# V's block means from a second load by VectorE and GpSimd instead of TensorE, K loaded by head pair, TensorE's tiles aligned

### Which function is being tuned?

```python
k_sum = k.reshape(B, H, nb, block, D).max(axis=3)       # block = 32, nb = 24
v_sum = v.reshape(B, H, nb, block, D).mean(axis=3)
scores_l = scale * np.matmul(q, k.transpose(0, 1, 3, 2))
mask_l = np.abs(pos[:, None] - pos[None, :]) < window   # window = 16
scores_s = scale * np.einsum('bhsd,bhnd->bhsn', q, k_sum) + np.log(block)
scores_all = np.concatenate([np.where(mask_l, scores_l, -1e9), scores_s], axis=-1)
a = np.exp(scores_all - np.max(scores_all, axis=-1, keepdims=True))
a = a / (np.sum(a, axis=-1, keepdims=True) + 1e-09)
attn = np.matmul(a, np.concatenate([v, v_sum], axis=2))
x = attn.transpose(0, 2, 1, 3).reshape(B * S, H * D)    # 1536 tokens of 512
x = moe(x)                                             # one of 8 experts for each token, 512-1024-512
out = (sigmoid(x @ w_gate) * (x @ w_val)) @ w_out       # 512-1536-512
```

### What was edited?

V is loaded a second time, a 32-row block on each partition (`v_blk`, 96 blocks for each half of the heads). VectorE reduces it for batch 0; GpSimd adds it up by halves for batch 1, behind its last key layout. SyncE then spreads the means into V's tiles by DMA. V's rows for tiles 1 to 5 are loaded by 18 transfers instead of 20, which stand behind the spread in SyncE's order. K is loaded by head pair and parted by VectorE (batch 0) or GpSimd (batch 1). The memsets of `q_t` and `k_all`'s pads move to GpSimd, most constants behind the first batch, and TensorE's tiles start at multiples of 512 or 2,048 B. The core of the diff (the same `align` argument stands at the other tiles that TensorE reads; `VG` is 96, `V_REST` is 18):

```diff
--- before.py
+++ after.py
...
-        def sb(name, shape, dt=F32, scope=ctx):
-            return scope.enter_context(nc.sbuf_tensor(name, shape, dt))
+        LINE = 512
+        PAGE = 2048
+
+        def sb(name, shape, dt=F32, scope=ctx, align=32):
+            return scope.enter_context(nc.sbuf_tensor(name, shape, dt, align_bytes=align))
...
+        stage = [[sb(f"stage_{w}{i}", [P, 512], align=PAGE) for w in "gvo"] for i in range(2)]
+        w_hi = [[sb(f"w_hi_{w}{i}", [P, 512], F32R, align=PAGE) for w in "gvo"] for i in range(2)]
+        w_lo = [[sb(f"w_lo_{w}{i}", [P, 512], F32R, align=PAGE) for w in "gvo"] for i in range(2)]
...
+        v_blk = [sb(f"v_blk{i}", [VG, SPAN, D], F32, att, LINE) for i in range(2)]
+        k_raw = sb("k_raw", [P, HP, TB // 2, 2, 2, D], F32, att, LINE)
+        k_in = sb("k_in", [P, HP, TB // 2, 2, 2, D], F32, att, LINE)
+        v_first = sb("v_first", [P, NT, HP, D], F32, att, LINE)
+        v_mid = sb("v_mid", [P, NT, HP, 2 * D], F32, att, LINE)
...
-            def load_k(b):
-                for i in range(TB // 2):
-                    rows = slice(i * 2 * P, (i + 1) * 2 * P)
-                    sp.dma_start(k_raw[:, i, :, :, :].rearrange("p h two d -> p h (two d)"),
-                                 k[b, :, rows, :].rearrange("h (p two) d -> p h (two d)", two=2)).then_inc(k_loaded[i], 16)
-
-            def load_v(b, tiles):
...
+            def load_k(b, hp):
+                for h in range(2):
+                    sp.dma_start(k_raw[:, hp, :, h, :, :].rearrange("p i two d -> p i (two d)"),
+                                 k[b, 2 * hp + h, :, :].rearrange("(i p two) d -> p i (two d)", p=P, two=2))\
+                        .then_inc(k_loaded[hp], 16)
+
+            def load_blocks(b, i):
+                sp.dma_start(v_blk[i][:, :, :].rearrange("p s d -> p (s d)"),
+                             v[b, i * HP:(i + 1) * HP, :, :].rearrange("h (n s) d -> (h n) (s d)", s=SPAN)).then_inc(blk_loaded[i], 16)
+
+            def load_v(n, parts, signal):
+                b, t = divmod(n, TB)
+                k0 = t * P - WINDOW
+
+                for i, (dst, row0, eo, lo, hi) in enumerate(((v_first[:, n, :, :], 0, 0, k0, k0 + P),
+                                                             (v_mid[:, n, :, 0:D], 0, 0, k0 + P, k0 + LOC),
+                                                             (v_mid[:, n, :, D:2 * D], KE, 1, k0, k0 + KM),
+                                                             (v_last[:, n, :, :], 0, 1, k0 + KM, k0 + LOC))):
+                    row0 -= lo
+                    lo, hi = max(lo, 0), min(hi, S)
+                    if i in parts:
+                        sp.dma_start(dst[row0 + lo:row0 + hi, :, :], v_eo[b, eo, lo:hi, :, :]).then_inc(signal, 16)
+
+            def load_v_rest(b):
+                n0 = b * TB
+                for dst, eo, row, tiles in ((v_first[:, n0 + 1:n0 + TB, :, :], 0, P - WINDOW, TB - 1),
+                                            (v_mid[0:SE, n0 + 1:n0 + TB - 1, :, 0:D], 0, 2 * P - WINDOW, TB - 2),
+                                            (v_mid[KE:P, n0 + 1:n0 + TB, :, D:2 * D], 1, P - WINDOW, TB - 1),
+                                            (v_last[0:SO, n0 + 1:n0 + TB - 1, :, :], 1, P + KM - WINDOW, TB - 2)):
+                    for a in range(HP):
+                        src = v_eo[b, eo, row:row + tiles * P, a, :].rearrange("(t p) d -> p t d", p=P)
+                        sp.dma_start(dst[:, :, a, :], src[0:dst.shape[0], :, :]).then_inc(v_loaded[b], 16)
+                load_v(n0 + TB - 1, (1, 3), v_loaded[b])
...
+            def spread(b, i):
+                sp.wait_ge(v_meant[i], b + 1)
+                n0 = b * TB
+                for hh in range(HP):
+                    hp, e = divmod(i * HP + hh, 2)
+                    dst = v_last[SO:SO + NSUM, n0:n0 + TB, hp, :] if e else v_mid[SE:SE + NSUM, n0:n0 + TB, hp, 0:D]
+                    sp.dma_start(dst, bc_mid(v_mean[i][hh * NSUM:(hh + 1) * NSUM, :], TB)).then_inc(v_spread[b][i], 16)
 
             load_q(0)
-            load_k(0)
-
-            sp.wait_ge(v_zeroed, 3)
-            load_v(0, range(TB))
+            for hp in range(HP):
+                load_k(0, hp)
+            for i in range(2):
+                load_blocks(0, i)
+
+            sp.wait_ge(v_zeroed, 5)
+            load_v(0, range(4), v_first_loaded)
             load_q(1)
+            spread(0, 0)
+            spread(0, 1)
+            load_v_rest(0)
             sp.dma_start(wgo[:, :, 0:E], w_gate.rearrange("(k p) e -> p k e", p=P)).then_inc(gates_loaded, 16)
             sp.dma_start(wgo[:, :, E:2 * E], w_out_gate.rearrange("(k p) e -> p k e", p=P)).then_inc(gates_loaded, 16)
 
             sp.wait_ge(q_turned, 1)
             load_q(2)
-
-            sp.wait_ge(k_parted, TB // 2)
-            load_k(1)
+            sp.wait_ge(k_parted, HP)
+            for hp in range(HP):
+                load_k(1, hp)
             sp.wait_ge(q_turned, 2)
             load_q(3)
-            sp.wait_ge(v_zeroed, 3 * B)
-            load_v(1, range(TB // 2))
+            for i in range(2):
+                load_blocks(1, i)
+            sp.wait_ge(v_zeroed, 6)
+            load_v(TB, range(4), v_loaded[1])
+            load_v_rest(1)
             sp.wait_ge(q_turned, 3)
             load_q(4)
...
                 sp.wait_ge(x_ready, n + 1)
                 sp.dma_start(x_dram[n * P:(n + 1) * P, :], x_tile[n % 2][:, :]).then_inc(x_stored[n % 2], 16)
+                if n == 3:
+                    for i in range(2):
+                        spread(1, i)
...
+                pool.memset(q_t[i][:, :, :], 0.0).then_inc(pads_made, 1)
+                pool.memset(k_all[:, :, i * TB, 0:WINDOW], 0.0).then_inc(pads_made, 1)
+                pool.memset(k_all[:, :, i * TB + TB - 1, LOC - WINDOW:LOC], 0.0).then_inc(pads_made, 1)
...
+            def part_k(hp):
+                pool.wait_ge(k_loaded[hp], 64)
+
+                pool.wait_ge(kt_turned, HP)
+                pool.tensor_copy(k_in[:, hp, :, :, :, :].rearrange("p i two h d -> p i h two d"), k_raw[:, hp, :, :, :, :])\
+                    .then_inc(k_parted, 1)
+
+            def sum_blocks(i, done):
+                pool.wait_ge(blk_loaded[i], 32)
+                half = SPAN // 2
+                while half:
+                    total = v_sum[i][:, :].rearrange("p (o d) -> p o d", o=1) if half == 1 else v_blk[i][:, 0:half, :]
+                    done += 1
+                    pool.tensor_tensor(total, v_blk[i][:, 0:half, :], v_blk[i][:, half:2 * half, :], ALU.add).then_inc(blk_step, 1)
+                    pool.wait_ge(blk_step, done)
+                    half //= 2
+                pool.tensor_scalar(v_mean[i][:, :], v_sum[i][:, :], 1.0 / SPAN, None, ALU.mult).then_inc(v_meant[i], 1)
+                return done
...
             for m in range(HP):
                 lay_out(m)
-            spread(0, HP)
-            for m in range(HP, B * HP - 1):
+            for hp in range(HP):
+                part_k(hp)
+            pool.memset(v_mid[:, TB:2 * TB, :, :], 0.0).then_inc(v_zeroed, 1)
+            constants()
+            for m in range(HP, B * HP):
                 lay_out(m)
-            spread(1, B * HP - 1)
-            lay_out(B * HP - 1)
+
+            for i in range(2):
+                pool.wait_ge(v_spread[0][i], 16 * HP)
+            sum_blocks(1, sum_blocks(0, 0))
...
-            def part_k(b, i):
-                act.wait_ge(k_loaded[i], 16 * (b + 1))
-                copy(k_in[:, i, :, :, :], k_raw[:, i, :, :, :].rearrange("p h two d -> p two h d")).then_inc(k_parted, 1)
...
-            def vsum_copy(b):
...
+                pe.wait_ge(k_parted, m + 1)
...
+                pe.wait_ge(k_parted, HP + hp + 1)
...
-            def sum_v(b):
...
-            pe.wait_ge(kt_copied, 2 * HP)
-            pe.wait_ge(consts_made, 1)
-            sum_v(0)
             turn_q(1, 1, 16)
-            pe.wait_ge(vsum_copied, 2)
+            pe.wait_ge(v_first_loaded, 64)
+            pe.wait_ge(v_spread[0][0], 16 * HP)
             outputs(0, 0, 0, 0)
...
-                        if c == 4 and place is not None:
-
-                            pe.wait_ge(vsum_spread, 2 * n + 2)
+                        if c == 2 and place == 0:
+                            pe.wait_ge(v_spread[0][1], 16 * HP)
+                        if c == 4 and place == 0:
+                            pe.wait_ge(v_loaded[0], 16 * V_REST)
+                        if c == 4 and place == TB - 1:
+                            pe.wait_ge(v_loaded[1], 16 * (V_REST + 4))
+                            for i in range(2):
+                                pe.wait_ge(v_spread[1][i], 16 * HP)
...
-            pe.wait_ge(k_parted, TB)
             tile(1, 1, place=1, units=K_UNITS[1])
             tile(2, 0, place=2, units=K_UNITS[2])
 
-            pe.wait_ge(kt_copied, 2 * HP + K_UNITS[2][4] + 1)
-            sum_v(1)
-            pe.wait_ge(vsum_copied, 2 * B)
```

(160 more changed lines are left out.)

42 lines of the change are left out of this document (4 added, 38 removed).

### What does the profiler show before the change?

One profiled execution on the slowest core, in us unless ns is written; L12 is line 12 of the kernel. 1 busy time (PEld: TensorE's weight loads), 2 busy tenths in 40 slices (PEclk: granted clock), 3 DMA queues, 4 the chain that ended last, 5 costly groups with the idle time before them and its releaser, 6 DMA issues.

```text
span 662.7 us, 9896 instructions
## 1 busy us (share of the span) xinstructions
PE 607.6 (92%) x3104; PEld 499.4 (75%) x3105; DVE 298.0 (45%) x679; ACT 258.8 (39%) x559; POOL 48.8 (7%) x105
## 2 busy tenths in 40 slices
PE   3889999981879999999949999999999999999997
PEld 3487699971668888888737888888888888888885
DVE  6355366657632732552214434344434343433332
ACT  5376377741523522442204333343334333433321
POOL 4120200000111111111110000000000000000000
PEclk9999999995889999999978999999999999999999
DMA  7764022212761451011036432323433333433301
GB/s 188 168 155 131 22 65 63 63 49 84 252 251 45 151 183 47 32 42 47 32 98 213 126 94 77 94 82 103 141 94 95 95 96 95 159 95 95 96 16 63
DMA packets 90697, 67.87 MB, mean 102 GB/s; under 512 B 32112, under 2 KB 75120, under 8 KB 90672
## 3 DMA queue, kind: packets, MB, share of 16 engines
q1 hardware_dynamic: 86704, 57.32, 29.7%
q0 software_dynamic: 2240, 7.08, 3.1%
q10 hardware_dynamic: 1728, 3.15, 1.3%
HBM read 58.10 MB, written 9.70 MB: 102 GB/s over the span
## 4 chain that ended last, share of the span: by engine, by line
PE 85%; DMA 5%; ACT 4%; DVE 4%; issue 2%; SPq 0%; DVEq 0%; POOLq 0%
PE bank L1076 10%; PE bank L1075 10%; PE bank L1077 10%; PE bank L1088 5%; PE bank L1086 5%; PE bank L1087 5%; PE bank L1025 4%; PE bank L845 4%; PE bank L1027 4%; PE bank L1026 4%; PE bank L1006 3%; PE bank L1004 3%; PE bank L1005 3%; PE bank L853 2%; PE bank L1013 2%; ACT probs L582 2%
## 5 line engine op out<-in xcount | busy, mean ns | idle before, releaser
L1391 DVE TENSOR_TENSOR hid<-bank,sig 128x512 f32<-128x512 f32 x36 | 24.9, 692 | 143.9 <-PE bank L1077 143.9
L1075 PE MATMUL bank<-x_hi,w_hi_g 128*128 128x512 f32 x144 | 58.1, 403 | 0.9 <-DVE x_lo L1384 0.9
L1076 PE MATMUL bank<-x_lo,w_hi_g 128*128 128x512 f32 x144 | 57.7, 401 | 0.0
L1077 PE MATMUL bank<-x_hi,w_lo_g 128*128 128x512 f32 x144 | 57.7, 400 | 0.0
L1076 PE MATMUL bank<-x_lo,w_hi_v 128*128 128x512 f32 x144 | 57.1, 396 | 0.0
L1088 PE MATMUL bank<-w_hi_o,hid_lo 128*128 128x512 f32 x144 | 57.0, 396 | 0.0
L1086 PE MATMUL bank<-w_hi_o,hid_hi 128*128 128x512 f32 x144 | 57.0, 396 | 0.0
L1087 PE MATMUL bank<-w_lo_o,hid_hi 128*128 128x512 f32 x144 | 56.9, 395 | 0.0
L1077 PE MATMUL bank<-x_hi,w_lo_v 128*128 128x512 f32 x144 | 56.8, 394 | 0.0
L1075 PE MATMUL bank<-x_hi,w_hi_v 128*128 128x512 f32 x144 | 56.6, 393 | 0.0
L582 ACT ACTIVATE probs<-probs,neg_max 128x184 f32<-128x184 f32 x96 | 42.2, 439 | 28.4 <-DVE neg_max L1180 28.1
(11 more groups left out here) (192 smaller groups left out, 1184.3 us busy)
## 6 DMA issues: line engine op xcount, KB each, us to landing
stage_g<-in_moe_w_gate_dram SPq DMA_DIRECT2D x36, 256.0 KB, 3.4
stage_v<-in_moe_w_val_dram SPq DMA_DIRECT2D x36, 256.0 KB, 3.8
stage_o<-in_moe_w_out_dram SPq DMA_DIRECT2D x36, 256.0 KB, 2.7
w_raw<-in_moe_w_dram SPq DMA_DIRECT2D x6, 1024.0 KB, 5.0
w_raw<-in_moe_w_dram SPq DMA_DIRECT2D x3, 2048.0 KB, 9.2
q_in<-in_q_dram SPq DMA_DIRECT2D x12, 256.0 KB, 3.3
k_raw<-in_k_dram SPq DMA_DIRECT2D x6, 512.0 KB, 6.0
x_tokens<-x_tile SPq DMA_DIRECT2D x12, 256.0 KB, 2.2
```

Source lines behind the costliest of these rows:

```text
L1075: pe.matmul(bank[w][:, :], w_hi[u][w][:, cols], x2_hi[:, tg, kk, :], start=(kk == 0), stop=False)
L1076: pe.matmul(bank[w][:, :], w_hi[u][w][:, cols], x2_lo[:, tg, kk, :], start=False, stop=False)
L1077: last = pe.matmul(bank[w][:, :], w_lo[u][w][:, cols], x2_hi[:, tg, kk, :], start=False, stop=(kk == KD - 1))
```

### What were the times without the change?

| | |
| --- | --- |
| median of 3 runs | 665.33 us |
| profiled execution, its time and its span | 664.47 us, 662.7 us |
| busy share of the span: TensorE, VectorE, ScalarE, GpSimd | 92%, 45%, 39%, 7% |
| chain that ended last: TensorE, transfers, ScalarE, VectorE | 85%, 5%, 4%, 4% |
| TensorE busy in 22 to 30 us, 40 to 60, 60 to 80, 110 to 130 | 8.00, 18.50, 17.83, 20.00 us |
| granted TensorE clock from 0 to 130 us | 1.00 |
| granted TensorE clock in 130 to 165, 165 to 300, 300 to 380 us, then to 663 | 0.73, 0.97, 0.91, 1.00 |
| VectorE's block maximum of K, 128x768 (`sum_keys`) | 0.95 us each |
| one matmul of 512 columns (lines 1075 to 1077, 1086 to 1088) | 393 to 403 ns |

### What was predicted before the run?

TensorE was taken to bound the kernel nearly throughout, busy 92% of the span. Terms -10.6 - 2 + 5.5 + 4 gave about -3 us, earlier keys perhaps 1 to 2 us more: likeliest 660.5 us, range 650 to 668.

### Did it help?

Run time went up by 1.2%.

The changed kernel is slower: 672.59 us (median of 4 runs, 671.9 to 674.45) against 664.56 us for the kernel before, 1.0122 times as long (95% interval 1.0089 to 1.0155). The profiled execution took 671.9 us, its span is 670.1 us; before they were 664.47 and 662.7 us. The forecast was 660.5 us, range 650 to 668.

A forecast was written before the change was run, and what follows sets the result against it.

The forecast's parts named there:

- TensorE's sums leave the chain: Attention, second batch: TensorE's matmuls summing V, with the wait for the copied sums, go from the chain, saving 10.6 us.
- ScalarE's copies of K leave the first tile: First tile of queries: three of ScalarE's K copies, 1.06 us each, go, saving about 2 us.
- The first tile of queries waits for the gate weights: Start of attention: gate weights issued behind both means and V's loads start the first tile at 36 to 37 us, losing 5.5 us.
- SyncE holds back tile 6's queries until GpSimd's sums for the second batch are done: Later attention: tile 6's queries wait for some 7 us of GpSimd additions; 4 us of stall allowed.
- I expect nothing of the alignment: TensorE's tiles: alignment gains nothing, as matmuls of 512 columns took 393 to 403 ns whichever tiles they read.
- The way to a slower kernel that the prediction named: SyncE's queue starts the first tile near 42 us, GpSimd's sums hold tile 4 by 8 us: 669 us; any slower 0.18.

The follow-up runs named there:

- the reordered kernels: The changed kernel with transfers issued in another order, five versions: 666.31, 665.67, 658.01, 652.71 and 651.75 us.
- both reorderings: The changed kernel with V's other rows and gate weights issued ahead of batch 0's means, and tile 6's queries ahead of batch 1's means: 658.01 us.

### Why was the prediction wrong?

**The outcome and its main cause.** Batch 0's tiles of 128 queries are called tiles 0 to 5 here, and a tile's time runs from one of VectorE's writes of `x_tile` to the next. The kernel became 8 us slower (664.6 to 672.6 us). The alignment alone, put into the kernel before, gained 10.4 us (654.2 us), so the rest of the change lost 18.4 us. The main cause of that loss is the order of SyncE's queue, in which transfers that TensorE needs at once stand behind transfers that it needs later and behind waits for the means. With the same transfers and the same arithmetic, only issued in another order, the kernel took 652.7 us, 19.9 us less. That is only 1.5 us faster than the kernel before with the alignment alone, timed separately: with most of the queue's loss gone, moving V's sums off TensorE is worth little here. Of those two profiles, the one without the sums on TensorE gains 8.2 us at tile 3 (10.4 against 18.6 us) and 1.6 us at tile 1, but ends tile 0 5.5 us later (45.65 against 40.17 us) and loses 4.1 us at tile 4 (13.1 against 9.0 us) and 1.2 us at tile 5. Its queue is not free of waits either: TensorE still waits 13.2 us for the first means.

**TensorE's sums leave the chain: right for the second batch.** The prediction took 10.6 us for it; tile 3, which had them in the kernel before, went from 18.61 to 8.81 us, 9.8 us less.

**ScalarE's copies of K leave the first tile: not shown.** The prediction took 2 us for it. From its first turned probabilities behind the sums or the wait to its mark, tile 0 took 8.6 us before (32.85 to 41.43 us) and 10.1 us after (43.48 to 53.62 us), part of it at half the clock, so a gain of 2 us can't be read off it. Tile 1, which the term didn't name, went from 10.40 to 8.95 us.

**The first tile of queries waits for the gate weights: right mechanism, mis-sized.** The prediction put its start at 36 to 37 us, behind SyncE's issues of V's means, V's rows and then the gate weights, and took 5.5 us for it; it started at 43.48 us and ended 12.2 us later than before. The issues were sized well: 24 of them, gate weights included, took 14.6 us (27.47 to 42.03 us), against 15 us for 26. The part that failed was the second mean, taken as ready at 19 to 20 us and ready at 27.4 us. VectorE's reductions of 2,048 elements took 3.63 and 3.58 us, not 2.5, and they began at 18.40 us, behind the first scores, with two copies and the fourth scores between them. The clock, which the prediction left out, added to it: it was 0.50 of full speed from 43 to 48 us, and four matmuls of scores took 1.44 us at 44.17 us and 0.79 us at 49.76 us. TensorE's program waits for the gate weights ahead of tile 0, although it first reads them in tile 1; a later place for that wait was not tried.

**SyncE holds back tile 6's queries until GpSimd's sums for the second batch are done: right mechanism, mis-sized.** The prediction allowed 4 us. GpSimd took 5.9 us and 5.9 us to the two means (85.96 to 91.88 us and 91.95 to 97.81 us), not 7 us in all, and four more issues stood behind them, ahead of the queries; TensorE waited 9.4 us and tile 4 took 10.6 us longer than before. With those queries issued ahead of the transfers that spread the means, tile 4 took 8.67 us and the kernel 665.7 us.

**Tile 2: missed.** The 22 loads of V's rows for batch 1 stood ahead of tile 4's queries and tile 0's store, and tile 2 took 17.23 us instead of 12.30 us. These loads waited in turn for GpSimd, which copied K and then cleared `v_mid` until 55.95 us; SyncE issued nothing from 51.53 to 55.98 us. With the first means' and tile 6's transfers in the better order, tile 2 took 18.5 us, and with the 22 loads moved behind tile 5's queries as well 12.3 us. The prediction had looked for such queueing only at the first tile and at tile 4.

**"I expect nothing of the alignment": wrong.** The argument was that matmuls of 512 columns took 393 to 403 ns whichever tiles they read. Those were all the gated layer's, whose weight tiles, by the declarations, all lie at the same distance from a multiple of 512 B, so the comparison could not show an effect of it. The expert layer's matmuls of the same shape had a median of 389 ns in the kernel before; their means of 395 to 408 ns hid it, raised by instructions of up to 793 ns. With the alignment alone the gated layer's went from 394 to 389 ns and that layer gained 8.4 us of the kernel's 10.4 us.

**The sum.** The prediction's terms were -10.6 us for the sums, -2 us for the copies, +5.5 us for the first tile and +4 us for tile 4. Measured are -9.8 us at tile 3, -1.5 us at tile 1 in place of the copies' term, +12.2 and +10.6 us, with +4.9 us for tile 2 and -8.3 us for the gated layer, which had no term. The way to a slower kernel that the prediction named, the first tile near 42 us and a hold of 8 us at tile 4, is what happened, to which it gave at most the 0.18 for any slower kernel. That its 669 us for this case lies near 672.6 us is in part luck, as it left out both tile 2 and the gated layer.

### What carries over to other kernels?

Work taken off the busiest engine is paid for in the queue that must then carry its data: walk an in-order queue of issues with each transfer's need time beside it, and keep a transfer that waits for a computed value behind all that is due sooner. Moving a block of loads to a better place moves part of the wait with it: with batch 1's 22 loads of V's rows issued later, tile 2 took 6.2 us less, but tiles 3 and 4 took 1.6 and 4.4 us more, and the kernel gained 5.3 us. So fewer issues may be worth as much as a better order; no run here tried it. To ask whether an operand's place matters, compare the same shape in two stages whose tiles lie differently, by the median and not by the mean.

### What did the runs show of the hardware?

- **Alignment of TensorE's operands.** A 128x512 matmul in float32r had a median of 394 ns in the gated layer before and 389 ns with the tiles at multiples of 512 and 2,048 B; from one product of gate and value to the next it was 8.43 us (294.9 / 35) and then 8.19 us (286.6 / 35). The alignment alone, in the kernel before, gave the same 389 ns and took the kernel from 664.6 to 654.2 us. By the order and sizes of the declarations, the gated layer's weight tiles began 3,424 B, and whole multiples of 2,048 B more, behind the first tile declared, no multiple of 64, while that layer's other operands and the experts' tiles, at 389 ns already, began at multiples of 64 B but not of 512 B. That points to the weight tiles' odd multiple of 32 B; it wasn't tried apart.
- **Issues took longer while more transfers were under way.** Four issues of V's rows took 2.23 us at 30.76 us in the changed kernel, and 6.67 us at 12.70 us with V's rows and the gate weights issued ahead of the means. A spread of one head's means took 0.78 us to issue nearly everywhere.
- **A long wait costs twice.** The 14.76 us wait was followed by 5 us at 0.50 of full clock, and the 9.38 us one by 4 us at 0.60.
- **A small VectorE operation ended only when GpSimd's did.** VectorE's 128x8 addition (`row_eps`) at the end of tile 0 took 0.17 us in the kernel before. In four of the reordered kernels it started while GpSimd was copying K or clearing `v_mid`, and took 0.39, 0.66, 2.17 and 3.43 us: it ended 0.02 to 0.4 us behind that copy or the clearing. With both reorderings it fell between two copies and took 0.17 us, and in the changed kernel it began 0.13 us ahead of the clearing and took 0.21 us. So moving K's copies and the clearing to GpSimd can hold VectorE as well.
